# Values and logits of an attention and mixture-of-experts kernel in column halves, with the sums of the exponentials from a column of ones

### Which function is being tuned?

```python
def _attn_ref(q, k, v, n_global, n_local):          # (4, 8, 768, 64), 8 global and 96 local keys
    scores = scale * np.matmul(q, k.transpose(0, 1, 3, 2)) + bias
    scores = np.where(keep, scores, -1e9)
    scores = scores - np.max(scores, axis=-1, keepdims=True)
    a = np.exp(scores)
    a = a / (np.sum(a, axis=-1, keepdims=True) + 1e-09)
    return np.matmul(a, v)

def _moe_ref(x, w_skip, w_gate, w1, w2):            # 3072 rows of 512, 8 experts of 1024
    do_compute = x @ w_skip > 0
    logits = x[do_compute] @ w_gate                 # the best expert of each row; a gated two-layer net, added to x
    ...

def _moe2_ref(x, w_gate, w_val, w_out):             # 1536 hidden
    return (1 / (1 + np.exp(-(x @ w_gate))) * (x @ w_val)) @ w_out
```

### What does the change do?

The tile of the values gets a 65th column, into which GpSimd writes ones once its transfer has landed. Each product with the values is made in two, for output rows 0 to 63 and 64 to 127, from the matching halves of the stationary operand's columns; so are the router's logits. The row sums are read from column 64 of the product, and ScalarE no longer accumulates them.

```diff
+    HV = HD + 1
+    HALVES = (slice(0, P // 2), slice(P // 2, P))
...
-            vs[i] = att(f"vs{i}", [P, 2, 2, NQ, HD], f32)
+            vs[i] = att(f"vs{i}", [P, 2, 2, NQ, HV], f32)
...
-        o_bank = pair67[:, 0:512]
+        o_bank = pair67[:, 0:2 * HV].rearrange("p (t d) -> p t d", t=2)
...
+            def sums_column(i):
+
+                pool.wait_ge(v_loaded[i % 2], 16 * (i // 2 + 1))
+                pool.memset(vs[i % 2][:, :, :, :, HD:HV].rearrange("p o t j d -> p (o t j) d"), 1.0).then_inc(v_ready, 1)
...
-                dve.wait_ge(exp_done, n + 1)
-                dve.tensor_scalar(rsum[:, s1 % 2, :], sums[:, s1 % 4, :], 1e-9, None, ALU.add).then_inc(norm_chain, 1)
+                dve.wait_ge(pv_done, n + 1)
+                dve.tensor_scalar(rsum[:, s1 % 2, :], o_bank[:, :, HD], 1e-9, None, ALU.add)\
+                   .then_inc(norm_chain, 1)
...
                 dve.wait_ge(norm_chain, 2 * n + 2)
-                dve.wait_ge(pv_done, n + 1)
...
-                if past(b, s, 4):
-                    act.wait_ge(oev_done, STEPS * b + s - 3)
                 for t in range(2):
                     ins = act.activation(prob[s % 2][:, t, lo:hi], score[s % 2][:, t, lo:hi], ACT.Exp,
-                                         bias=lowest[:, s % 2, t:t + 1], scale=-1.0,
-                                         accum_out=sums[:, s % 4, t:t + 1])
+                                         bias=lowest[:, s % 2, t:t + 1], scale=-1.0)
...
-                    pe.wait_ge(v_loaded[pr % 2], 16 * (i // 2 + 1))
+                    pe.wait_ge(v_ready, i + 1)
...
                 for t in range(2):
-                    dst = o_bank[:, t * HD:(t + 1) * HD]
                     if qi:
-                        pe.matmul(dst, probT[s1 % 2][:, t, 0, :], vs[pr % 2][:, 1, t, qi, :], start=True, stop=False)
-                    ins = pe.matmul(dst, probT[s1 % 2][:, t, 1, :], vs[pr % 2][:, 0, t, qi, :],
-                                    start=(qi == 0), stop=True)
+                        for rows in HALVES:
+                            pe.matmul(o_bank[rows, t], probT[s1 % 2][:, t, 0, rows], vs[pr % 2][:, 1, t, qi, :],
+                                      start=True, stop=False)
+                    for rows in HALVES:
+                        ins = pe.matmul(o_bank[rows, t], probT[s1 % 2][:, t, 1, rows], vs[pr % 2][:, 0, t, qi, :],
+                                        start=(qi == 0), stop=True)
...
                 for c in range(KC):
-                    ins = pe.matmul(parts[0][:, t, 0:NE + 1], rows[:, c, :], router[:, c, :],
-                                    start=(c == 0), stop=(c == KC - 1))
+                    for half in HALVES:
+                        ins = pe.matmul(parts[0][half, t, 0:NE + 1], rows[:, c, half], router[:, c, :],
+                                        start=(c == 0), stop=(c == KC - 1))
```

More of the change, by code:

```diff
@@ L120, in build @@
         lowest = small("lowest", [P, 2, 2], f32)
-        sums = small("sums", [P, 4, 2], f32)
         rsum = small("rsum", [P, 2, 2], f32)
@@ L211, in build @@
         at_spot = beside("at_spot", [P, NQ, SLOT], f32r)
-        beside = place(SMALL + 2 * UNIT + 4 * 4 * NQ * (P + SPAN) + 4 * 4 * NQ * HD)
+        beside = place(SMALL + 2 * UNIT + 4 * 4 * NQ * (P + SPAN) + 4 * 4 * NQ * HV)
         lasth = beside("lasth", [P, NQ, DM], f32r)
@@ L258, in build @@
         pt_bank = [banks[4], banks[5]]
-        o_bank = pair67[:, 0:512]
+        o_bank = pair67[:, 0:2 * HV].rearrange("p (t d) -> p t d", t=2)
         t_bank = pair67[:, 512:1024]
         def routing_parts(bank):
-            return [bank[:, P:P + NQ * LPAD].rearrange("p (t e) -> p t e", e=LPAD),
-                    bank[:, 2 * P:2 * P + (NQ + 1) * NE].rearrange("p (t e) -> p t e", e=NE)]
+            at = 2 * HV + 14
+            return [bank[:, at:at + NQ * LPAD].rearrange("p (t e) -> p t e", e=LPAD),
+                    bank[:, 3 * P:3 * P + (NQ + 1) * NE].rearrange("p (t e) -> p t e", e=NE)]
         parts_beside, parts_last = routing_parts(pair67), routing_parts(banks[1])
         last_bank = [t_bank, banks[0][:]]
-        all_banks = [t[:] for t in banks] + [o_bank, t_bank]
+        all_banks = [t[:] for t in banks] + [pair67[:, 0:512], t_bank]
         def split_of(parity, j):
@@ L315, in build @@
         v_loaded = [sem(f"v_loaded{i}") for i in range(2)]
+        v_ready = sem("v_ready")
         logit_done = sem("logit_done")
@@ L715, in _ @@
             pool.iota(spot[:], pattern=[[1, SLOT]], base=0, channel_multiplier=0, **loose).then_inc(spot_done, 1)
+            for i in range(2):
+                sums_column(i)
             for m in range(4, 6):
@@ L778, in body @@
                         split_qk(m)
+                    i = NPAIR * b + g // 3 + 1
+                    if g % 3 == 2 and 2 <= i < NB * NPAIR:
+                        sums_column(i)
                     if b == 0 and g in (2, 4, 6, 8):
@@ L1085, in o_evac @@
                 dve.tensor_tensor(xs[of % 2][:, qi, 2 * HD * pr:2 * HD * (pr + 1)].rearrange("p (t d) -> p t d", t=2),
-                                  o_bank[:, 0:2 * HD].rearrange("p (t d) -> p t d", t=2),
+                                  o_bank[:, :, 0:HD],
                                   total.unsqueeze(2).to_broadcast([P, 2, HD]), ALU.mult).then_inc(oev_done, 1)
@@ L2137, in laid_out @@
     prev[:, :, 1:, p - glob:] = own[:, :, 0:1, 0:glob]
+    own, prev = [np.pad(t, ((0, 0),) * 4 + ((0, 1),)) for t in (own, prev)]
     own_prev = np.stack([own, prev], axis=1).transpose(0, 4, 1, 2, 3, 5)
```

### What did one profiled run look like?

The page is one execution under the profiler, slowest core; times in us unless marked ns, Lnnn a source line. Parts: engine busy times, 40 slices in busy tenths (PEclk is TensorE's granted clock), DMA queues, the critical chain, the costliest instruction groups (busy, mean ns, idle before and its releaser), DMA issues.

```text
span 1079.8 us, 18032 instructions
## 1 busy us (share of the span) xinstructions
PE 1043.8 (97%) x6010; PEld 907.7 (84%) x6011; DVE 684.3 (63%) x1626; ACT 530.0 (49%) x1112; POOL 283.2 (26%) x362
## 2 busy tenths in 40 slices
PE   7899988999979999999999999999999999999998
PEld 7799887998968999988778888888888888888887
DVE  4855758456555565465587777757777684777553
ACT  2646766467244453352544455634445463454443
POOL 6652478344401111113022230002222001222200
PEclk9957989589889999999999999999999999999999
DMA  5424463343786676372341123452112343110243
GB/s 211 158 86 151 165 233 125 135 170 128 268 274 223 216 243 233 135 256 81 134 137 43 56 59 88 127 169 86 59 59 59 88 134 110 59 59 20 63 134 96
DMA packets 60051, 143.85 MB, mean 133 GB/s; under 512 B 5952, under 2 KB 12096, under 8 KB 59968
## 3 DMA queue, kind: packets, MB, share of 16 engines
q1 hardware_dynamic: 53872, 121.71, 33.9%
q0 software_dynamic: 6096, 21.10, 5.6%
HBM read 114.39 MB, written 28.40 MB: 132 GB/s over the span
## 4 chain that ended last, share of the span: by engine, by line
PE 89%; DVE 4%; DMA 3%; issue 2%; POOL 1%; SPq 1%; ACT 0%; POOLq 0%; DVEq 0%
PE bank L2011 30%; PE bank L1749 14%; PE bank L1751 13%; PE bank L1750 13%; PE bank L1799 4%; PE bank L1779 4%; PE bank L1798 4%; PE bank L1813 2%; PE bank L1743 1%; DVE score L983 1%; PE bank L1808 1%; DMA raw<-in_qk_dram 1%; PE bank L1946 1%; SPq L578 1%; PE bank L2001 1%
## 5 line engine op out<-in xcount | busy, mean ns | idle before, releaser
L2011 PE MATMUL bank<-xh,ws_h 128*128 128x512 f32 x490 | 190.9, 390 | 1.6 <-ACT p L1672 1.6
L2011 PE MATMUL bank<-xl,ws_h 128*128 128x512 f32 x490 | 190.7, 389 | 0.0
L2011 PE MATMUL bank<-xh,ws_l 128*128 128x512 f32 x490 | 190.6, 389 | 0.0
L849 POOL TENSOR_TENSOR p<-p,p 128x512 f32<-128x512 f32 x35 | 46.4, 1324 | 390.9 <-DVE p L1361 390.9
L1749 PE MATMUL bank<-woh,hh 128*128 128x512 f32 x288 | 112.9, 392 | 0.0
L1751 PE MATMUL bank<-woh,hl 128*128 128x512 f32 x288 | 112.2, 390 | 0.0
L1750 PE MATMUL bank<-wol,hh 128*128 128x512 f32 x288 | 112.1, 389 | 0.0
L2011 PEld LDWEIGHTS bank<-xh,ws_h 128*128 128x128 f32 x490 | 92.0, 188 | 21.4 <-ACT p L1672 2.0
L2011 PEld LDWEIGHTS bank<-xl,ws_h 128*128 128x128 f32 x490 | 92.0, 188 | 19.1
L2011 PEld LDWEIGHTS bank<-xh,ws_l 128*128 128x128 f32 x490 | 92.0, 188 | 19.1
L1468 ACT ACTIVATE prob<-score,lowest 128x256 f32<-128x256 f32 (+1 forms) x192 | 92.1, 482 | 28.0 <-DVE lowest L983 27.6
(11 more groups left out here) (278 smaller groups left out, 2433.2 us busy)
## 6 DMA issues: line engine op xcount, KB each, us to landing
wraw<-in_w_dram SPq DMA_DIRECT2D x64, 512.0 KB, 5.4
graw<-in_w_gated_dram SPq DMA_DIRECT2D x36, 512.0 KB, 3.5
woraw<-in_w_out_dram SPq DMA_DIRECT2D x72, 256.0 KB, 2.7
raw<-in_qk_dram SPq DMA_DIRECT2D x48, 288.0 KB, 5.1
vs<-in_own_prev_dram SPq DMA_DIRECT2D x16, 768.0 KB, 4.3
mixed<-xs SPq DMA_DIRECT2D x12, 512.0 KB, 3.3
xq<-mixed SPq DMA_DIRECT2D x12, 512.0 KB, 6.1
out_dram<-ostage SPq DMA_DIRECT2D x22, 256.0 KB, 2.0
```

Of the source, the lines that this page charges most:

```text
L849: pool.tensor_tensor(p7[:], p7[:], p1[:], ALU.add).then_inc(u3_done, 1)
L2011: ins = pe.matmul(bank, w[:, a + k], x[:, q, k], start=(first and k == 0 and i == 0), stop=(k == 1 and i == 2), skip_group_check=not first)
```

### How long did it take before?

| | before |
|---|---|
| time, median of 3 runs | 1073.58 us (1071.37 to 1075.5) |
| span of the profiled execution | 1079.8 us |
| its TensorE busy | 1043.8 us (97%), 6010 matmul instructions |
| its TensorE weight loads busy | 907.7 us (84%) |
| its VectorE, ScalarE, GpSimd busy | 684.3, 530.0, 283.2 us |
| products with the values, L1799 and L1798 | 83.1 and 70.2 us busy in 384 and 320 instructions |
| exponentials, L1468 | 92.1 us busy in 192 |
| chain that ended last | PE 89%, DVE 4%, DMA 3%, issue 2% |
| span 100 to 150 us | PE busy 46.35 us, granted clock 0.97 |
| span 60 to 100 us | PE busy 40.00 us, granted clock 0.59 |

### What was expected?

The prediction took TensorE's weight loads as the limit where the change acts. From 1073.6 us it added 3 us for additional instructions and 15 us for the division, less 5 us of ScalarE's relief: 1086 us, range 1055 to 1110.

### What happened to the run time?

New time over old: 1.073, so slower.

| | before | after |
|---|---|---|
| time, median | 1074.54 us (1071.37 to 1082.8, 4 runs) | 1154.16 us (1150.83 to 1158.77, 4 runs) |
| ratio | | 1.073, 95% interval 1.066 to 1.080: slower |
| profiled execution | span 1079.8 us | 1150.83 us, span 1149.3 us |
| last transposes of the attention stage begin | 275.4 us | 343.7 us |
| TensorE busy over the stage, from 24 us on | 236.20 of 251 us | 210.81 of 320 us |

The account below looks back on a forecast made before the run.

Parts of the forecast that it names:

- the sum: Whole kernel: 1073.6 us before, plus 3 for instructions, plus 15 for the division, less 5 from ScalarE, gives 1086 us.
- the division: Between one step's values and the next: guard, q's low part and reciprocal now wait for the products, 15 us exposed.
- the forecast of an unchanged rate: TensorE's values: half the columns per load but twice the loads, so a step stays at 0.88 us.
- its rival: Values and logits: column halves load and stream together, step 0.44 us, kernel 1037 us; chance of faster by over 0.5%: 0.28.
- 704 additional instructions: TensorE's doubled weight loads: a few ns of fixed cost on each, 2 to 5 us, entered as 3 us.
- 15 us exposed: Late division: 0.4 to 0.5 us exposed per pair of steps at full clock, over some 34 of the 48 pairs.
- 5 us given back by ScalarE: ScalarE, nearly saturated, sheds the read of its accumulator; its relief gives back about 5 us.
- 0.75 us of new latency: VectorE in every even step: 0.17 + 0.42 + 0.16 us for guard, q's low part and reciprocal, now behind the values.

### Why was the prediction wrong?

The prediction was 1086 us with a range of 1055 to 1110 us and the measured time is 1154.16 us. The direction was right, but by luck: the cause of the loss was not in the sum, and without it the kernel would have been faster (0.985 of the kernel before).

**The main cause: a new wait on GpSimd, which the prediction left out.** It said: "What is added to the path is the division." The change also adds a wait of TensorE for a column of ones that GpSimd writes, and the column's place in GpSimd's program makes it slow. It stands behind a split of q and k whose transfer is requested only when TensorE has finished the values of the current pair. TensorE then waited for that transfer, the split and the column at the start of 13 pairs, 95.6 us in the trace. With the column written ahead of that split the kernel took 1072.84 us, 0.997 of the kernel before. With the ones brought by the transfer, and no write by GpSimd at all, it took 1055.6 us, 0.985 of the kernel before. The late column put alone into the kernel before made it 1.118 times as long; there TensorE also ran at a lower granted clock, 0.70 over the stage after 0.84, so that the waits cost more than their length. The write itself is 0.14 us; what was to be costed was the place.

The place could be seen in the listing and the trace before. In the listing, SyncE asks for the next parts of q and k behind its wait for the values of the pair before. In the trace, GpSimd idles on that very transfer, here in the waits of GpSimd, 24 to 280 us, of the kernel before:

```profile
POOL qh L679 <- DMA raw<-in_qk_dram: 108.6, 13, 14.7
```

Idle time of an engine off the path looks like room for more work. Here it was the opposite: an engine that stands at a wait for up to 14.7 us delays whatever is put behind that wait, and what was put there is needed by TensorE.

**Halves: the forecast of an unchanged rate failed.** It said that a load's time goes with its columns, so that a step with twice the loads stays at 0.88 us. The trace shows four instructions of a half in 0.12 us, where two of full width took 0.22 us, so that a step takes about 0.5 us. Two instructions, one of each half, take 0.06 us together, about what one alone would take if its time went with its columns (0.055 us). This fits halves that run side by side; the error was to add them up one after another. No run took a half by itself, so the overlap is read from the rate. The products with the values and the logits in halves, and nothing else changed, gave 1046.61 us, 0.971 of the kernel before. The prediction had the mechanism as its rival, at 42 us and 8 us more for the logits; of that 31 us came about. Two parts of the difference are known. TensorE waits more for VectorE then (26.7 us after 13.6 us). And the 42 us took eight instructions in each of 96 steps, but the first step of each pair has four: the 704 instructions of the trace, at half of 0.11 us, give 39 us. The 704 additional instructions of the sum also left out 192 of the logits.

The Trainium skill, "TensorE: Matmul & The Clock Gate", section "LDWEIGHTS (loading the stationary operand)", gives a load's time as its columns over 1.2, in ns; by that, an estimate is 107 ns for 128 columns and 53 ns for 64. The trace before agrees for 128 columns at the full granted clock, with 0.11 us per instruction (154.2 to 159.8 us, clock 1.00), and not at the lower one, with 0.21 us (150.4 to 153.8 us, clock 0.50); the halves at 0.03 us each are faster than it by nearly two. The measurement decides. The Trainium skill, "TensorEngine Tiling (Array Packing)", section "Tiling Modes", has the array as two tiles of 128 rows and 64 columns, and says: "Different tiles can execute LdWeights and Matmul in parallel". The rate of the halves agrees, for fp32 with 64 and with 65 moving columns.

**The division: a cost as forecast, but too small, and its way only in part.** It had 15 us exposed and 5 us given back by ScalarE, 10 us in all. At full width, with ones from the transfer, the shift of the sums cost 2.4% (1.5 to 3.3%), about 26 us. Beside halves it cost 1.4%, by 0.985 against 0.971. Both contain the 65th column and its transfer. With the late column kept, the sums put back on ScalarE took 15.6 us off, and this leaves the 65th column in place.

The chain of guard, q's low part, reciprocal and multiplication stands behind the products, 0.90 us from 156.24 to 157.14 us in the trace after. The forecast added the first three durations up to 0.75 us of new latency. The records overlap: in the trace before the multiplication starts 0.61 us after the guard (134.41 and 135.02 us), and in the trace after also 0.61 us (156.24 and 156.85 us). As for what TensorE then loses, with the late column kept its waits on the multiplication were 12.7 us with the late division and 4.8 us without it. With ones from the transfer they hardly grew (28.6 us after 26.7 us beside halves, 15.7 us after 13.6 us at full width). So the exposed latency is shown for a part of the cost; the rest is open.

**The sum.** Relative to the kernel before: halves -2.9%, the 65th column and the division behind the products +1.4%, and the column by GpSimd at its late place the rest, from 0.985 to 1.073, +8.8% or about 94 us. Of that a column ahead of the split leaves 1.1%. The shares come from different kernels and from two chips, so each is good to a percent or so.

### What carries over to other kernels?

When a change makes the critical engine wait for a small piece of work on another engine, do not cost the piece but its place in that engine's program: list what stands ahead of it, and ask of each wait there what releases it. If one of them is released by the critical engine itself, one step later than now, there is a ring, and each turn costs a full transfer. A constant can come with the transfer, as the ones did here, and need no write at all.

### What did the runs show of the hardware?

- Two fp32 products on 64 columns each of TensorE's array, with output partitions 0 to 63 and 64 to 127, take little more than half the time of one on 128 columns: four instructions in 0.12 us against two in 0.22 us, weight loads included, with 64 or 65 moving columns. Their load records last 138 ns (median), those of full width 192 ns.
- An fp32 instruction with 128 weight columns and 64 moving ones takes 0.11 us at a granted clock of 1.00 and 0.21 us at 0.50 (154.2 to 159.8 us and 150.4 to 153.8 us of the trace before). A transpose's instruction with 128 moving columns takes 0.11 us as well at 1.00 (four in 0.44 us).
- Thirteen waits of 6.8 us on average cost more than their sum. In the kernel with the late column alone, 89 us of waits went with 40 us more busy time for the same instructions, at a mean granted clock of 0.70 where it was 0.84.
